# Attention, soft experts and a gated product in one kernel: the slot softmax in two parts, spread row steps, moved pair transposes, one held group of loads

## The chip, the cores and the metric

One core of one Trainium2 chip. The metric is the device time of one execution in microseconds, as the median of the runs. The kernel before runs in 278.32 us (3 runs, 277.98 to 278.52).

## What is computed

A linear attention with per-channel decay (4 batches, 8 heads, 768 steps, head size 48), whose output x is 3072 tokens x 384, goes through a soft mixture of 8 experts with 4 slots each and then through a gated product:

```python
for t in range(S):
    cur = einsum('bhd,bhe->bhde', u[None] * kt, vt)
    y[:, :, t] = einsum('bhd,bhde->bhe', rt, state + cur)
    state = wt[..., None] * state + einsum('bhd,bhe->bhde', kt, vt)
...
logits = x @ phi                                   # 3072 x 32
d = softmax of logits over the tokens (columns)
slot_input = (d.T @ x).reshape(E, S_per_e, D)
slot_out[e] = relu(slot_input[e] @ w1[e]) @ w2[e]
c = softmax of logits over the slots (rows)
y = c @ slot_out
out = ((y @ w_a) * (y @ w_b)) @ w_out
```

## The kernel before, in words

Work is tiled in 24 units n = 4q + b of 128 steps (q one of six groups of 128 steps, b the batch). Everything is fp32, and each engine has its own program, written out by hand, with semaphores between them.

**Attention.** TensorE (PE) runs a loop over q whose body is written out for b = 0 to 3. For a unit it does attend, the decay sums of the unit two ahead, carried_in (which completes x), the scores and the state product of the next unit (semaphore pe_kv), bonus_sums, in b = 0 the logits of the group before inside `pe.If(q > 0)`, bonus_back, keys_back and x_back (the transposed x, kept by ACT as xT). GpSimd (POOL) makes kk, rkT and z; ACT the logarithm of w (log_decay), the exps and most copies (keep_x, keep_xT); DVE rr, att, the states (next_state, with s_sum, and carry_state) and x (keep_x). SyncE issues every load, in the order of its program: three loads w, rk and v of a unit, each held by the semaphores of the buffer's last users, and between them the weights of experts 0 to 3 in pieces. Units 0 to 4 are loaded ahead of the loop (w and rk; v 0 to 2); in step n = 0 it loads w 5, rk 5 and v 3. Behind the attention it loads experts 4 and 5, then, by PE's progress (pe_h, pe_so), experts 6 and 7, w_a, w_b, w_out.

**Slot softmax.** logits(q) leaves the transposed logits of group q, 32 rows (slots) for each b, in lgT. After the last unit PE runs small filler products (keep_warm), x_back(23), logits(5) and turns lgT back (lg_bank). DVE takes the maximum over all tokens, PE turns and broadcasts it, DVE subtracts it (tok_parts, cshift_done), ACT exps it, and PE sums exps times x into A0: 24 slot sums of 385 columns (the last column is the sum of exps), semaphore pe_si. ACT keeps si_part, PE adds its four row groups with stack_id, DVE writes si_z.

**Row softmax.** DVE takes the row maxima of lg_bank and subtracts them into c_row, ACT exps (rexp_done) and copies half of each row behind it (the wrap), and DVE turns the row sums into row_scale.

**Pairs.** For each unit GpSimd multiplies c_row with its shifted self (pair_products: cc, cc_last), PE turns the products back (pairs_back, 4 transposes, every fourth unit one more for cc_last), and ACT (even units) or DVE (odd units) copies them out (keep_products) through three PSUM banks. pairs_back(0) stands behind the slot sums, pairs_back(1) behind the stack_id products, 2 and 3 behind hidden(0), and the rest behind the experts as cc_units says.

**Experts.** For e = 0 to 7 PE does hidden_back(e) (transposes, after ACT's Relu), hidden(e + 1), slots_out(e) and the pairs of cc_units[e]. Then slots_through w_a and w_b, the products qq of GpSimd and DVE, 12 terms of G, and the output products.

Line 996 of the profile is the helper that issues every product of PE; transposes have their own lines: 1041 bonus_back, 1072 keys_back, 1109 x_back, 1184 logits_back, 1215 pairs_back. In the profile's names, bank pairs are called cum, sc and xp, and xT lives in lg, c_row.

## Time and profile before

| | us |
|---|---|
| median of 3 runs | 278.32 |
| the profiled execution | 279.33 |
| its span, first to last instruction | 277.6 |
| PE busy in the span | 255.1 (92%) |
| DVE, ACT, POOL busy | 159.5, 136.3, 128.1 |
| mean granted clock | 0.982 |

The page gives busy time by engine, the span in 40 slices, the chain of work that ended last, groups of instructions and DMA issues; the other views answer for a stretch of time. All times within the execution are microseconds from the start of the span.
### The profile page before, as it was taken

To read this page: it belongs to the slowest core of one execution; us is meant where nothing else is said; L and a number is where in the kernel's file an instruction comes from. 1 tells how busy PE (TensorE), PEld (TensorE's weight loads), DVE (VectorE), ACT (ScalarE), POOL (GpSimd) and SP (SyncE) were. 2 spreads that over 40 slices of the span, in tenths; PEclk is the share of its full clock that TensorE was granted. 3 is DMA by queue.
4 is the path that set the end of the run, shared out by engine and by line. 5 is a ranking of instruction groups with operands and counts; after the bars stand their busy time and mean duration, and the time that the engine had idled before them with its cause. 6 is when DMAs were issued, how large, how long until landed. Compare 5 with 4: busy or idle time off the path is not lost.

```text
span 277.6 us, 12971 instructions
## 1 busy us (share of the span) xinstructions
PE 255.1 (92%) x5441; PEld 200.1 (72%) x5441; DVE 159.5 (57%) x351; ACT 136.3 (49%) x329; POOL 128.1 (46%) x144
## 2 busy tenths in 40 slices
PE   5839679999999999999999999979999899999995
PEld 4728568888888888877565554545555599999995
DVE  2243647897978978776632413399652784344410
ACT  4536558888888888733432221210000855545541
POOL 4745546786867868621898872066530000000000
PEclk9797999999999999999999999979999999999999
DMA  6963529999999999879659999700000022222222
GB/s 207 390 195 130 190 91 307 327 326 394 360 332 388 357 325 396 312 266 397 247 161 327 380 411 404 255 0 2 0 0 1 0 71 90 90 95 85 85 85 85
DMA packets 28490, 59.44 MB, mean 214 GB/s; under 512 B 2480, under 2 KB 21552, under 8 KB 28464
## 3 DMA queue, kind: packets, MB, share of 16 engines
q1 hardware_dynamic: 28464, 59.11, 59.8%
q8 instruction: 15, 0.25, 0.4%
q14 instruction: 11, 0.09, 0.1%
HBM read 54.38 MB, written 4.72 MB: 213 GB/s over the span
## 4 chain that ended last, share of the span: by engine, by line
PE 80%; POOL 5%; DVE 5%; issue 5%; ACT 4%; DMA 1%; POOLq 0%; ACTq 0%
PE bank L996 22%; PE cum L996 16%; PE xp L996 15%; PE sc L996 12%; PE bank L1072 5%; POOL kk L503 4%; PE bank L1109 3%; PE bank L1215 2%; ACT e_neg L582 2%; PE xp L1041 1%; PE xp L1215 1%; DMA w_in<-in_w_dram 1%; PE sc L1259 1%; DVE g_lo L956 1%; DVE c_lo L972 0%
## 5 line engine op out<-in xcount | busy, mean ns | idle before, releaser
L503 POOL TENSOR_TENSOR kk<-rk_in,e_neg 128x512 f32<-128x512 f32 x24 | 28.4, 1185 | 32.9 <-ACT e_neg L582 32.9
L996 PE MATMUL bank<-g_hi,c_hi 128*128 128x384 f32 x96 | 32.2, 335 | 0.8 <-DVE g_lo L956 0.8
L996 PE MATMUL bank<-g_lo,c_hi 128*128 128x384 f32 x96 | 32.1, 334 | 0.0
L996 PE MATMUL bank<-g_hi,c_lo 128*128 128x384 f32 x96 | 32.1, 334 | 0.0
L546 POOL TENSOR_TENSOR cc<-c_row 128x512 f32<-128x512 f32 x24 | 27.9, 1165 | 8.7 <-ACT c_row L665 5.1
L509 POOL TENSOR_TENSOR rkT<-rk_in 128x512 f32<-128x512 f32 x24 | 30.8, 1281 | 0.9 <-DMA rk_in<-in_rk_dram 0.9
L739 ACT ACTIVATE o_sb<-bank,row_scale 128x384 f32<-128x384 f32 x24 | 14.0, 582 | 27.5 <-PE bank L996 27.5
L564 POOL TENSOR_TENSOR q<-bT,aT 128x512 f32<-128x512 f32 (+1 forms) x12 | 16.3, 1358 | 21.2 <-DVE bT L915 11.2
L972 DVE TENSOR_TENSOR c_lo<-ccT_a,c_hi 128x512 fp32r<-128x512 f32 x18 | 12.4, 692 | 20.5 <-ACT c_hi L727 20.5
L516 POOL TENSOR_TENSOR z<-v_in,bon 128x384 f32<-128x384 f32 x24 | 20.0, 834 | 8.7 <-ACT bon L599 4.6
L582 ACT ACTIVATE e_neg<-cum 128x520 f32<-128x520 f32 x24 | 14.5, 603 | 14.4 <-PE cum L996 14.4
L996 PE MATMUL cum<-wo_sb,qq 128*128 128x384 f32 x48 | 19.2, 525 | 2.1 <-DVE qq L926 2.1
L803 DVE TENSOR_TENSOR att<-sc,mask 128x512 f32<-128x512 f32 x24 | 16.5, 689 | 7.2 <-PE sc L996 7.1
L996 PE MATMUL cum<-mask,lnw 64*64 64x65 f32 x768 | 18.1, 233 | 2.0 <-issue 1.6
L1072 PE MATMUL bank<-ident,kk 128*128 128x128 f32 x96 | 15.5, 282 | 4.5 <-POOL kk L503 2.0
L996 PEld LDWEIGHTS bank<-g_hi,c_hi 128*128 128x128 f32 x96 | 18.0, 188 | 1.5 <-DVE c_lo L972 1.5
L996 PE MATMUL sc<-rr,kk 64*64 64x64 f32 x768 | 17.5, 227 | 1.6 <-issue 1.6
L785 DVE TENSOR_TENSOR rr<-rk_in,cum 128x512 f32<-128x512 f32 x24 | 16.2, 677 | 3.3 <-ACT cum L587 3.3
L996 PEld LDWEIGHTS bank<-g_lo,c_hi 128*128 128x128 f32 x96 | 18.0, 188 | 0.0
L996 PEld LDWEIGHTS bank<-g_hi,c_lo 128*128 128x128 f32 x96 | 18.0, 188 | 0.0
L996 PE MATMUL sc<-wo_sb,qq 128*128 128x384 f32 x48 | 17.7, 492 | 0.0
L996 PEld LDWEIGHTS cum<-mask,lnw 64*64 64x64 f32 x768 | 15.3, 145 | 2.7 <-issue 2.7
(183 smaller groups left out, 599.3 us busy)
## 6 DMA issues: line engine op xcount, KB each, us to landing
rk_in<-in_rk_dram SPq DMA_DIRECT2D x24, 512.0 KB, 5.4
w_early<-in_moe_w_dram SPq DMA_DIRECT2D x12, 512.0 KB, 6.0
w_early<-in_moe_w_dram SPq DMA_DIRECT2D x8, 768.0 KB, 7.5
w_late<-in_moe_w_dram SPq DMA_DIRECT2D x4, 1536.0 KB, 10.0
w_early<-in_moe_w_dram SPq DMA_DIRECT2D x4, 1536.0 KB, 9.6
w_in<-in_w_dram SPq DMA_DIRECT2D x24, 192.0 KB, 4.6
v_in<-in_v_dram SPq DMA_DIRECT2D x24, 192.0 KB, 5.5
out_dram<-o_sb SPq DMA_DIRECT2D x24, 192.0 KB, 1.9
```

The costliest lines, as they stand in the source:

```text
L503: g.tensor_tensor(by_chunk(kk[:, n % 2]), by_chunk(rk_in[:, n % RKB, 1]), dec, ALU.mult).then_inc(kk_done, 1)
L509: g.tensor_tensor(rkT[:, n % 2], rk_in[:, n % RKB, 0], rk_in[:, n % RKB, 1], ALU.mult).then_inc(rk_done, 1)
L516: g.tensor_tensor(z[:, n % 2], v_in[:, n % VB], bon[:, n % 2].unsqueeze(2).to_broadcast([P, H, D]), ALU.mult).then_inc(z_done, 1)
L546: g.tensor_tensor(cc[:, b].rearrange("p (d i) -> p d i", i=NS), window(row, 0, 0, ND), window(row, 0, 1, ND), ALU.mult)
L564: g.tensor_tensor(q2[:, t % 2, (d - 1) * NS:].rearrange("p (d i) -> p d i", i=NS), slots_of(bT, t, ND + 1 - d), shifted(aT, t, d, ND + 1 - ...
L582: s.activation(e_neg[:, n % 2], cum, ACT.Exp, scale=-1.0).then_inc(e_neg_done, 1)
L739: s.activation(o_sb[:, b % B], bank[6 + b % 2][:, 0:DM], ACT.Copy, scale=row_scale[:, bass.ds(n, 1)]).then_inc(o_done, 1)
L785: ve.tensor_tensor(by_chunk(rr[:, n % 2]), by_chunk(rk_in[:, n % RKB, 0]), e_pos[:, :, :, 0:TC], ALU.mult).then_inc(rr_done, 1)
L803: ve.tensor_tensor(att, scores2, mask[:, 0:TC].unsqueeze(1).unsqueeze(1).to_broadcast([P, 2, HP, TC]), ALU.mult).then_inc(mask_done, 1)
L972: ve.tensor_tensor(c_lo[:, b % CB].rearrange("p a t -> p (a t)").unsqueeze(1), src, c_hi[:, b % CB].bitcast(F32).rearrange("p a t -> p (a ...
L996: return t_.matmul(o, lhsT, rhs, start=start, stop=stop, skip_group_check=True)
L1072: last = t_.transpose(YB[:, a * P:(a + 1) * P], kk[:, b % 2, a], ident[:, :])
```

## The change

The column softmax is split: groups 0 to 4 ("early") are exped in the transposed layout with the maximum M_E of each row (one slot of one batch), once logits(4) are there, group 5 ("late") with its own M_L. The exps are turned by PE and copied token-wise by ACT, and the slot sums run as early_sums(0) to (4) into A1 and one late sum into A0. When the true maximum of a slot is known, the factors F_E and F_L rescale the two sums, which DVE adds. Row maxima, subtraction, exps and wraps are done in two parts (16 units and 8), the four steps of row_scale are spread over experts 2 to 5, the pairs 0 to 3 stand further back, s_sum is left out for the last four units, whose sum no one reads, SyncE's step n = 0 waits for the state products of units 0 and 1, and the loads of expert 5 also wait for two transposes of exps, whose memory they overwrite. The buffers e_early, e_early_tok, e_late lie in rkT, si_z and lg.

```diff
+        M_E, NEG_E, M_L, NEG_L, M_ALL, F_E, F_L, SUM, INV = (small[:, i:i + 1] for i in range(9))
+        e_early = rkT.rearrange("p i a t -> p (i a t)")[:, 0:(NQ - 1) * P].rearrange("p (q t) -> p q t", t=P)
+        e_early_tok = si_z.rearrange("p k c -> p (k c)")[:, 0:(NQ - 1) * P].rearrange("p (n s) -> p n s", s=NS)
+        e_late = lg_flat[:, DM + P:DM + 2 * P]
+        e_late_tok = lg_flat[:, DM + 2 * P:DM + 3 * P].rearrange("p (n s) -> p n s", s=NS)
...
-        cc_units = [range(n, n + c) for n, c in ((4, 3), (7, 3), (10, 3), (13, 3), (16, 2), (18, 2), (20, 1), (21, 1))]
+        cc_units = [range(n, n + c) for n, c in ((1, 3), (4, 3), (7, 3), (10, 3), (13, 3), (16, 3), (19, 2), (21, 1))]
...
             for n in range(NT):
+                if n == 0:
+                    sp.wait_ge(pe_kv, 2)
                 if n + 5 < NT:
                     load_w_of(n + 5)
                     load_rk_of(n + 5)
...
             sp.wait_ge(pe_x, NT)
             sp.wait_ge(x_done, NT + AHEAD)
+            sp.wait_ge(pe_eT, 2)
             load_w1(5)
             load_w2(5)
...
-            pool.wait_ge(pe_logits, NQ)
-            pool.wait_ge(lgT_done, NQ + AHEAD)
+            pool.wait_ge(pe_si, 1)
             g.memset(si_z, 0.0).then_inc(zero_done, 1)
-            pool.wait_ge(rexp_done, 2)
             def pair_products(q, b):
                 n = q * B + b
+                if b == 0 and q in (0, 4):
+                    pool.wait_ge(rexp_done, 2 if q == 0 else 4)
                 if q > 0:
                     pool.wait_ge(pe_cc, (q - 1) * B + b + 1)
...
                 s.activation(xT[n % XTB], MB[:, 0:DM], ACT.Copy).then_inc(xT_done, 1)
+            def keep_exps(units, src, turned):
+                act.wait_ge(pe_eT, turned)
+                act.wait_ge(x_done, NT - 1 + AHEAD)
+                s.activation(e_early_tok[:, units], src.rearrange("p (n s) -> p n s", s=NS), ACT.Copy).then_inc(eT_done, 1)
...
                 if n + 1 < NT:
                     bonus_tokenwise(n + 1)
+                if n == NT - 1:
+                    keep_exps(slice(0, 4 * B), YB, 1)
+                    keep_exps(slice(4 * B, NT - B), KB[:, P:2 * P], 2)
                 keep_x(n)
                 if n + 2 < NT:
                     keys_tokenwise(n + 2)
                 keep_xT(n)
                 if n == NT - 3:
+                    act.wait_ge(lgT_done, NQ - 1 + AHEAD)
+                    act.wait_ge(cmax_done, 1)
+                    act.wait_ge(pe_bonT, NT)
+                    s.activation(e_early, lgT[:, 0:NQ - 1], ACT.Exp, bias=NEG_E).then_inc(cexp_done, 1)
+                if n == NT - 3:
                     act.sem_inc(bonT_done, 2)
+            act.wait_ge(pe_logits, NQ)
+            act.wait_ge(cmax_done, 2)
+            s.activation(e_late, logits_ps, ACT.Exp, bias=NEG_L).then_inc(cexp_done, 1)
             logits_out(NQ - 1)
...
-            for i, (units, _src) in enumerate(tok_parts):
-                act.wait_ge(cshift_done, i + 1)
-                s.activation(lg[:, units], lg[:, units], ACT.Exp).then_inc(cexp_done, 1)
-            act.wait_ge(rshift_done, 2)
-            s.activation(c_row[:, :, 0:NS], c_row[:, :, 0:NS], ACT.Exp).then_inc(rexp_done, 1)
-            act.wait_ge(rexp_done, 1)
-            s.activation(c_row[:, :, NS:DBL], c_row[:, :, 0:HALF], ACT.Copy).then_inc(rexp_done, 1)
+            def row_exps(part):
+                units = lg_parts[part]
+                act.wait_ge(rshift_done, part + 1)
+                s.activation(c_row[:, units, 0:NS], c_row[:, units, 0:NS], ACT.Exp).then_inc(rexp_done, 1)
+            def row_wraps(part):
+                units = lg_parts[part]
+                act.wait_ge(rexp_done, 2 * part + 1)
+                s.activation(c_row[:, units, NS:DBL], c_row[:, units, 0:HALF], ACT.Copy).then_inc(rexp_done, 1)
+            act.wait_ge(pe_eT, 3)
+            s.activation(e_late_tok, KB[:, 2 * P:3 * P].rearrange("p (n s) -> p n s", s=NS), ACT.Copy).then_inc(eT_done, 1)
+            row_exps(0)
+            act.wait_ge(pe_cbc, 1)
+            s.activation(F_E, RB[:, 0:1], ACT.Exp, bias=M_E, scale=-1.0)
+            s.activation(F_L, RB[:, 0:1], ACT.Exp, bias=M_L, scale=-1.0).then_inc(factors_done, 1)
             act.wait_ge(pe_si, 1)
-            s.activation(si_part[:, 0:2 * P], A0[:, 0:2 * P], ACT.Copy).then_inc(si_part_done, 1)
-            s.activation(si_part[:, 2 * P:XW], A0[:, 2 * P:XW], ACT.Copy).then_inc(si_part_done, 1)
+            act.wait_ge(factors_done, 1)
+            s.activation(si_part, A1[:, 0:XW], ACT.Copy, scale=F_E).then_inc(si_part_done, 1)
+            row_wraps(0)
...
+            row_exps(1)
+            row_wraps(1)
+            hidden_out(0)
             keep_products(0)
-            hidden_out(0)
-            keep_products(2)
             for e in range(E):
                 if e + 1 < E:
...
-            act.wait_ge(rscale_done, 1)
+            act.wait_ge(rscale_done, 4)
...
@@ -815,7 +858,11 @@
                     dve.wait_ge(sum_done, n - B + 1)
                 ve.tensor_tensor(s_odd[:, n % 2], kv2[:, 0], scaled(n, 0), ALU.mult).then_inc(s_odd_done, 1)
                 dve.wait_ge(s_odd_done, n + 1 + AHEAD)
-                ve.tensor_tensor(s_sum[:, n % 2], kv2[:, 1], s_odd[:, n % 2], ALU.add).then_inc(kv_read, 1)
+                if n < NT - B:
+                    ve.tensor_tensor(s_sum[:, n % 2], kv2[:, 1], s_odd[:, n % 2], ALU.add).then_inc(kv_read, 1)
+                else:
+                    dve.sem_inc(kv_read, 1)
...
-            dve.wait_ge(lgT_done, NQ - 1 + AHEAD)
-            ve.tensor_reduce(small[:, 1:2], lgT[:, 0:NQ - 1], mybir.AxisListType.XY, ALU.max).then_inc(cmax_done, 1)
-            dve.wait_ge(lgT_done, NQ + AHEAD)
-            link(ve.tensor_reduce(small[:, 2:3], lgT[:, NQ - 1], AX_X, ALU.max))
-            ve.tensor_tensor(small[:, 0:1], small[:, 1:2], small[:, 2:3], ALU.max).then_inc(cmax_done, 1)
-            dve.wait_ge(pe_lg, 2)
-            ve.tensor_reduce(row_max[:, 0:2 * B], lg_bank[0][:, 0:2 * B], AX_X, ALU.max)
+                if n == NT - 3:
+                    dve.wait_ge(lgT_done, NQ - 1 + AHEAD)
+                    link(ve.tensor_reduce(M_E, lgT[:, 0:NQ - 1], mybir.AxisListType.XY, ALU.max))
+                    ve.tensor_scalar(NEG_E, M_E, -1.0, None, ALU.mult).then_inc(cmax_done, 1)
+            def row_maxima(part):
+                units = lg_parts[part]
+                dve.wait_ge(pe_lg, part + 1)
+                link(ve.tensor_reduce(row_max[:, units], lg_bank[part], AX_X, ALU.max))
+            def row_shift(part):
+                units = lg_parts[part]
+                ve.tensor_tensor(c_row[:, units, 0:NS], lg_bank[part],
+                                 row_max[:, units].unsqueeze(2).to_broadcast([P, units.stop - units.start, NS]),
+                                 ALU.subtract).then_inc(rshift_done, 1)
+            row_maxima(0)
+            dve.wait_ge(pe_logits, NQ)
+            link(ve.tensor_reduce(M_L, logits_ps, AX_X, ALU.max))
+            ve.tensor_scalar(NEG_L, M_L, -1.0, None, ALU.mult).then_inc(cmax_done, 1)
+            ve.tensor_tensor(M_ALL, M_E, M_L, ALU.max).then_inc(cmax_done, 1)
+            row_shift(0)
             dve.wait_ge(pe_cmax, 1)
             ve.tensor_reduce(c_row_max[0:1], RB[0:1, 0:P].rearrange("p (b s) -> p s b", s=NS), AX_X, ALU.max).then_inc(cmax_row_done, 1)
-            ve.tensor_reduce(row_max[:, 2 * B:4 * B], lg_bank[0][:, 2 * B:4 * B], AX_X, ALU.max)
...
-            dve.wait_ge(rexp_done, 1)
-            link(ve.tensor_reduce(row_max[:, :], c_row[:, :, 0:NS], AX_X, ALU.add))
-            link(ve.tensor_scalar(row_max[:, :], row_max[:, :], 1e-9, None, ALU.add))
-            link(ve.reciprocal(row_max[:, :], row_max[:, :]))
-            ve.tensor_tensor(row_scale[:, :], row_max[:, :], row_max[:, :], ALU.mult).then_inc(rscale_done, 1)
+            dve.wait_ge(pe_si, 2)
+            dve.wait_ge(factors_done, 1)
+            dve.wait_ge(si_part_done, 1)
+            ve.scalar_tensor_tensor(si_part, A0[:, 0:XW], F_L, si_part, ALU.mult, ALU.add).then_inc(si_part_done, 1)
+            row_maxima(1)
+            row_shift(1)
+            def row_scales(step):
+                if step == 0:
+                    dve.wait_ge(rexp_done, 3)
+                    ve.tensor_reduce(row_max[:, :], c_row[:, :, 0:NS], AX_X, ALU.add).then_inc(rscale_done, 1)
+                elif step == 1:
+                    dve.wait_ge(rscale_done, 1)
+                    ve.tensor_scalar(row_max[:, :], row_max[:, :], 1e-9, None, ALU.add).then_inc(rscale_done, 1)
+                elif step == 2:
+                    dve.wait_ge(rscale_done, 2)
+                    ve.reciprocal(row_max[:, :], row_max[:, :]).then_inc(rscale_done, 1)
+                elif step == 3:
+                    dve.wait_ge(rscale_done, 3)
+                    ve.tensor_tensor(row_scale[:, :], row_max[:, :], row_max[:, :], ALU.mult).then_inc(rscale_done, 1)
...
-            keep_products(1)
-            keep_products(3)
+            link(ve.tensor_scalar(SUM, RB[:, 0:1], 1e-9, None, ALU.add))
+            ve.reciprocal(INV, SUM).then_inc(slot_scale_done, 1)
             for e in range(E):
                 dve.wait_ge(pe_hT, e + 1)
                 if e >= 2:
                     dve.wait_ge(pe_so, e - 1)
                 ve.tensor_copy(hT[:, e % 2].rearrange("p c s -> p (c s)"), bank[2 + e % 2][:, 0:FG]).then_inc(hT_done, 1)
+                row_scales(e - 2)
...
-            keep_warm(5)
-            x_back(NQ - 1, B - 1)
-            keep_warm(3)
-            logits(NQ - 1, NT)
...
-            pe.wait_ge(lgT_done, NQ - 1 + AHEAD)
+            def slot_sums(q, dst, exps, start, stop):
+                pe.wait_ge(x_kept, (q + 1) * B)
+                for b in range(B):
+                    last = mm(dst[NS * b:NS * (b + 1), 0:XW], exps[:, b], x_sb[:, q * B + b], start=start, stop=stop)
+                return last
+            def early_sums(q):
+                pe.wait_ge(eT_done, 1 if q < 4 else 2)
+                return slot_sums(q, A1, e_early_tok[:, q * B:(q + 1) * B], q == 0, q == NQ - 2)
+            pe.wait_ge(cexp_done, 1)
             for q in range(4):
+                last = t_.transpose(YB[:, q * P:(q + 1) * P], e_early[:, q], ident[:, :])
+            last.then_inc(pe_eT, 1)
+            pe.wait_ge(kv_read, NT + AHEAD)
+            t_.transpose(KB[:, P:2 * P], e_early[:, 4], ident[:, :]).then_inc(pe_eT, 1)
+            for q in range(NQ - 1):
                 last = logits_back(q)
             last.then_inc(pe_lg, 1)
-            logits_back(4)
+            x_back(NQ - 1, B - 1)
+            early_sums(0)
+            logits(NQ - 1, NT)
+            early_sums(1)
+            early_sums(2)
+            pe.wait_ge(cmax_done, 3)
+            t_.transpose(RB[0:1, 0:P], M_ALL, ident[:, :]).then_inc(pe_cmax, 1)
+            pe.wait_ge(cexp_done, 2)
+            pe.wait_ge(eT_done, 2)
+            t_.transpose(KB[:, 2 * P:3 * P], e_late, ident[:, :]).then_inc(pe_eT, 1)
+            early_sums(3)
+            pe.wait_ge(cmax_row_done, 1)
+            for g in range(4):
+                last = mm(RB[NS * g:NS * (g + 1), 0:1], c_row_max[0:1], ones[0:1, 0:1])
+            last.then_inc(pe_cbc, 1)
+            early_sums(4).then_inc(pe_si, 1)
+            pe.wait_ge(eT_done, 3)
             pe.wait_ge(lgT_done, NQ + AHEAD)
-            logits_back(5).then_inc(pe_lg, 1)
-            keep_warm(2)
-            pe.wait_ge(cmax_done, 2)
-            t_.transpose(RB[0:1, 0:P], small[:, 0:1], ident[:, :]).then_inc(pe_cmax, 1)
-            keep_warm(2)
-            pe.wait_ge(cmax_row_done, 1)
-            mm(KB[:, 0:NS], ones[0:1, :], c_row_max[0:1]).then_inc(pe_cbc, 1)
-            keep_warm(3)
+            slot_sums(NQ - 1, A0, e_late_tok, True, True).then_inc(pe_si, 1)
+            logits_back(NQ - 1).then_inc(pe_lg, 1)
+            for _i in range(2):
+                mm(YB[:, 0:P], ones[:, :], ones[:, :])
...
-            pe.wait_ge(x_kept, NT)
-            for q in range(NQ):
-                pe.wait_ge(cexp_done, 1 if q == 0 else 2 if q < 4 else 3)
-                for b in range(B):
-                    last = mm(A0[NS * b:NS * (b + 1), 0:XW], lg[:, q * B + b], x_sb[:, q * B + b], start=q == 0, stop=q == NQ - 1)
-            last.then_inc(pe_si, 1)
-            pairs_back(0)
-            pe.wait_ge(si_part_done, 1)
-            for kt in range(2):
-                mm(C1[:, kt * NS:(kt + 1) * NS], si_part[:, kt * P:(kt + 1) * P], stack_id[:, :])
             pe.wait_ge(si_part_done, 2)
-            mm(C1[:, 2 * NS:3 * NS], si_part[:, 2 * P:3 * P], stack_id[:, :]).then_inc(pe_siT, 1)
+            for kt in range(KT):
+                last = mm(KB[:, kt * NS:(kt + 1) * NS], si_part[:, kt * P:(kt + 1) * P], stack_id[:, :])
+            last.then_inc(pe_siT, 1)
             for g in range(4):
                 last = mm(RB[NS * g:NS * (g + 1), 0:1], stack_id[:, :], si_part[:, DM:XW])
             last.then_inc(pe_sisum, 1)
-            pairs_back(1)
             pe.wait_ge(siz_done, 1)
...
             hidden(0)
-            pairs_back(2)
-            pairs_back(3)
+            pairs_back(0)
             for e in range(E):
                 hidden_back(e)
```

## Rows read from the trace of the kernel before

**Rows 1.** Page, part 4: shares of the chain that ended last
```profile
PE 80%; POOL 5%; DVE 5%; issue 5%; ACT 4%; DMA 1%; POOLq 0%; ACTq 0%
```

**Rows 2.** Chain that ended last, 12 to 45 us: start us, us, what
```profile
17.12 3.83 issue
...
22.10 1.04 PE xp L996 x32
...
24.86 1.33 PE sc L996 x60
...
28.50 0.38 issue
...
31.94 1.77 issue
...
36.55 1.59 issue
...
42.05 0.93 PE sc L996 x62
```

**Rows 3.** DMA queues, 16 to 21 us: packets, MB, share of 16 engines
```profile
q8 instruction: 1, 0.02, 3.7%
```

**Rows 4.** DMA queues, 31 to 33.8 us
```profile
q8 instruction: 1, 0.02, 2.1%
```

**Rows 5.** SyncE's queue by time, 0 to 60 us: start us, us, op
```profile
11.54 3.21 SPq L390 DMA_DIRECT2D w_in<-in_w_dram  x2
14.86 0.37 SPq L385 DMA_DIRECT2D rk_in<-in_rk_dram  x1
...
17.87 1.85 SPq L385 DMA_DIRECT2D rk_in<-in_rk_dram  x1
```

**Rows 6.** Busy time by stretch: us, PE, PEld, DVE, ACT, POOL, clock, DMA
```profile
22.70:26.00 3.30, 3.30 (x147) 3.27 (x140) 1.03 (x3) 1.73 (x5) 1.12 (x1) 0.62 0.03 10
```

**Rows 7.** PE by time, 119 to 138 us: start us, us, what, releaser
```profile
124.76 0.55 PE L1109 MATMUL bank<-ident,x_odd 128*128 128x128 f32 x3
...
129.98 4.09 PE L996 MATMUL xp<-x_sb,lg 128*32 128x385 f32 x48 [0.18 <-ACT lg L661]
...
135.09 0.75 PE L996 MATMUL cum<-stack_id,lg 128*128 128x32 f32 x6
```

**Rows 8.** Chain that ended last, 123 to 140 us
```profile
126.80 0.81 PE cum L1184 x6
...
136.60 1.43 PE cum L996 x24
```

**Rows 9.** DVE by time, 117.5 to 138 us
```profile
127.16 0.29 DVE L843 TENSOR_REDUCE small<-lgT 128x1 f32<-128x128 f32 x1 [1.73 <-ACT lgT L619]
```

**Rows 10.** Groups by line, DVE: us busy, mean ns of one
```profile
L956 DVE TENSOR_TENSOR g_lo<-cum,g_hi 128x384 fp32r<-128x384 f32 x2 | 1.0, 548 | 0.0
```

**Rows 11.** ACT by time, 117.5 to 140 us
```profile
138.10 0.38 ACT L682 ACTIVATE lg<-cum 128x256 f32<-128x256 f32 x1 [2.21 <-PE cum L996]
```

**Rows 12.** Chain that ended last, 139 to 170 us
```profile
139.53 1.43 PE cum L996 x24
...
143.93 1.43 PE cum L996 x24
...
148.96 1.43 PE cum L996 x24
...
162.50 1.43 PE cum L996 x24
...
166.57 1.43 PE cum L996 x24
```

**Rows 13.** GpSimd by time, 117.5 to 160 us
```profile
133.18 1.14 POOL L546 TENSOR_TENSOR cc<-c_row 128x512 f32<-128x512 f32 x1 [5.12 <-ACT c_row L665]
...
152.35 1.15 POOL L546 TENSOR_TENSOR cc<-c_row 128x512 f32<-128x512 f32 x1 [0.70 <-PE xp L1215]
```

**Rows 14.** PE by time, 168 to 187 us
```profile
182.38 2.90 PE L996 MATMUL cum<-wo_sb,qq 128*128 128x384 f32 x4 [2.06 <-DVE qq L926]
```

24 lines of the change are left out of this document (6 added, 18 removed).

## Prediction

> **What bounds the kernel now.** I read the page's chain first, then the chain by time in three stretches, and for each gap in it the view that explains it. TensorE (PE) carries 80% of the chain that ended last, and 5% is "issue", time in which it waited for nothing that the profile shows [rows 1]. So a change pays where it fills or shortens a gap in PE's chain, or takes work from it. Three stretches matter.
>
> The start, 12 to 45 us. While the attention loop runs through its body for the first time, PE stops four times for "issue" [rows 2]. The longest follows bonus_sums(2): an ACT copy and then 3.83 us of nothing, until PE goes on at 20.95 us, 4.2 us after its last matmul. The semaphores of the next operation, bonus_back(1), were all raised before 17 us. What runs then is one packet of the queue q8, which carries instructions: 3.7% of 16 engines over 5 us, thus 0.037 x 16 x 5 = 2.96 us for 16 KB [rows 3]. Around the stop at 31.94 us the same packet takes 0.021 x 16 x 2.8 = 0.94 us [rows 4], and that stop is 1.77 us, the one at 36.55 us 1.59 us [rows 2]. I read the stops as PE waiting for its own code, and the first one as stretched by the transfers beside it: SyncE had issued w 5 (the second of the two w loads of the first row), rk 5, w 6 and rk 6 from about 14.4 us on [rows 5]. It stands where the loop skips its If (q > 0).
>
> The stop costs twice. In 22.70 to 26.00 us the granted clock is 0.62 [rows 6], a mix of the two levels 1.2 and 2.4 GHz, after PE had done nothing until 20.95 us and then only transposes. The score and state products of unit 2 take 1.33 us there and 0.93 us at full clock [rows 2].
>
> The middle, 123.5 to 136.6 us. After the last unit PE has only fillers, x_back, logits(5), and its first slot sum waits until 129.98 us, for a chain PE, DVE, ACT over the column maximum; the 24 slot sums (48 records) then take 4.09 us [rows 7], and hidden(0) starts at 136.53 us (136.60 in the chain) [rows 8]. The experts' stretch, 139 to 170 us, is PE without real gaps; its hidden products start at 139.53, 143.93, 148.96 and so on [rows 12].
>
> **The hold of the loads.** SyncE now waits for pe_kv 2 before w 5. State product 1 ends at about 16.4 us. Behind it on the queue stand w 5, rk 5, v 3, w 6, rk 6, v 4; one issue takes about 0.4 us [rows 5], so they go out from 16.5 to 18.7 us. Their users come much later (ln of w 5 at 25.3 us, keys of unit 5 after 35 us), so lateness costs nothing. When code is wanted, near 16.5 us, the queues are empty; then the packet takes 0.96 us instead of 2.96, and PE resumes at 18.95. Gain 2.0 us, between 0 (the packet is slow for another reason, or the held loads meet it all the same) and 4.2 - 1.77 = 2.4.
> The clock: PE idles 2.2 us instead of 4.2 and matmuls start at 20.0 instead of 22.0 us. The shorter stops of 1.77 and 1.59 us were followed by no low stretch, so I take it that the clock stays. Unit 2's four product groups, from 22.10 to 26.20 us, took 4.1 us; by 0.93/1.33 they take 2.9 at most: 1.2 us, 1.5 with the attend and decay groups, which shrink more. From that I take off the next code block, which the slow clock now hides and a fast PE will meet, as the stop of 0.38 us [rows 2]: 1.5 - 0.4 = 1.1 us, between 0 and 1.5. Sum of the start: 2.0 + 1.1 = 3.1 us.
> The Trainium skill, Runtime: NRT & Kernel Launch, Instruction fetch mechanics, says that an engine's code comes in 16 KiB blocks by a DMA queue that its sequencer drives, that this is mostly hidden, but that a taken branch out of the fetched window waits for its block. The trace agrees on the branch (3.83 us at the skipped If). By the rule of the hidden crossing nothing would come off for the next block and the forecast below would be 0.4 us lower; the stops of 0.38, 1.77 and 1.59 us, at no branch, speak against it [rows 2].
>
> **The slot softmax in two parts.** Exps of groups 0 to 4 use their own maximum M_E per slot row, those of group 5 another, M_L, and the two sums are combined with factors. So most slot sums no longer wait for the last logits. Step by step, on the clock of the trace of before.
> Unit 21: DVE reduces 640 columns (0.81 us), negates, and ACT exps them. DVE is free from 119.1 us as s_sum is dropped for the last four units (0.36 us each), and must be back at 120.16 for keep_x(22); 119.1 + 0.81 + 0.2 = 120.1. That fits within 0.1 us, which I charge. ACT idles from 119.3 to 121.3 us, and the exp of 640 columns takes 0.7.
> Units 22, 23: the fillers of 123.53 us become 5 transposes of exps and 5 of logits. Six such transposes take 0.81 us [rows 8], so ten end near 124.7, when x_back starts anyway (124.76 [rows 7]). The ACT copies of the turned exps (0.60 + 0.28) start at 124.2, and keep_x and keep_xT of unit 23 end within 0.1 us of before. Cost 0.
> logits(5) ends at 126.63 as before. early_sums(0) fits into the wait ahead of it, where three fillers were. Five of six groups of sums are left, 4.09/6 = 0.68 us each [rows 7], with two transposes (0.2) and four one-row products (0.2): 126.63 + 3.41 + 0.4 = 130.45. Beside them DVE takes M_L (0.29 us [rows 9]), the negative, M_ALL, row_shift(0) and the slot maxima: done by 128.6 us; ACT exps group 5 at 127.4, turns it, has both factors by 129.6 and scales the early sum by 130.5. None is later than PE.
> Then DVE combines: 385 columns from PSUM and SBUF, nearest row 0.55 us [rows 10]. If it has to wait for the pair product that GpSimd then runs, up to 1.14 us more [rows 13]; I take 0.55, since DVE's operations with one operand in PSUM showed no such wait. That gives 131.15. From the first of the stack_id products to hidden(0) it was 135.09 [rows 7] to 136.53 us with some 0.4 us of pairs_back(1) on the path between; without it 1.1. hidden(0) starts at 132.3, 4.2 us earlier. Row step 1 (two DVE operations, 0.8 us) ends at 132.1 and is just covered; without that cover it costs up to 0.4.
>
> **Moved pair transposes.** Units 0 and 1 now come back behind hidden(0). Before, hidden_back(0) stood 2.5 us behind hidden(0)'s start (two pairs, one cc_last). Now one pair stands there, and the Relu binds: 1.43 [rows 8] + 0.07 + 0.38 [rows 11] + 0.1 = 2.0, so 0.5 us is won. Of the groups behind experts 0 to 6, before (4 to 6) to (20), the periods were 4.40 (143.93 - 139.53), 5.03, 4.94, 4.63, 3.97, 4.07, 3.53. Now they are of 3, 3, 3, 3, 3, 3 and 2 units: 4.45, 4.40, 5.03, 4.94, 4.63, 4.40, 4.07, that is 31.9 for 30.6 [rows 12]. Cost 1.35 us, net 0.85, near two units of 0.44.
> GpSimd must keep ahead. Its first product starts when the first part of the row exps is wrapped, 130.7 instead of 133.18 us [rows 13], at 1.32 us a unit. Unit 3 ends at 136.0 and is wanted at 138, unit 10 at 146.3 and wanted at 151; before, it was GpSimd that waited for PE from 152.35 on [rows 13]. The memset of si_z, now behind the early sums, ends at 130.7 and costs nothing.
> The spread row_scale steps (up to 0.95 us of DVE each) lie between a hT copy and the next pair copy, where DVE idles 2 to 3 us. Nobody needs them before the output.
> The expert loads 5 wait for two transposes near 124.2 us and went out at 124.8: nothing. The loads of experts 6 and 7, w_a, w_b, w_out are issued off PE's progress, which at their points is 4 to 5 us earlier, against 3.2 at their use.
> Sum of the middle: 4.2 + 0.5 - 1.35 - 0.1 = 3.2 us.
>
> **The sum.** 3.1 + 3.2 = 6.3 us. The profiled execution took 279.33 us (277.6 span and 1.7 around it), 1.0 above the median of the runs, 278.32; the same edit gives 273.0 for it and **272.0 us** for the median. One unknown is kept in the range: at 182.38 us PE starts the G products at the low clock after 2 us of idling, 2.90 us for the first four records [rows 14], about 1.45 at full clock. It can stay away with the new timing, for some 1.2 us less; I leave it.
>
> **Rivals.** Partial hold: the packet is still slowed, or the clock falls anyway, or the held loads, bunched from 18 to 23 us, stretch the next block. Then the start gives 0.5 to 2, and the time is 273.1 to 274.6, say 274.0. Speaks for it: the hold opens only at the moment at which the code is wanted. Against: between the issue of a load and its first bytes about 1 us passes.
> The hold does nothing (the slow packet has another cause, such as the jump itself): only the middle's 3.2 is left, 275.1. For it: other code packets ran at 1 us in full traffic.
> The middle is mis-sized: the combine waits for GpSimd, pair copies hold the three banks. 1.1 + 1 us of 3.2 go: about 274.0.
> The clock falls in the middle: fillers that were matmuls are gone and 13 transposes in a row stand there. The only low stretches seen followed 2 us or more of idling. If it fell, 4.09 us of sums at the score products' ratio 1.33/0.93 cost 1.8 more: 273.8.
> Slower: the bunched loads sit in front of the next code blocks as w 5 and rk 5 did before the first. One stretched block costs 2.96 - 0.94 = 2.0 us. Four blocks follow; if the first gains nothing and two are stretched, 4.0 outweighs the middle's 3.2, and with three the result is 278.3 - 3.2 + 6.0 = 281.1. The held loads would have to be in flight at 21, 24 and 28 us; they are gone by 23.
>
> **Chances.** Forecast 0.46; partial hold 0.21; hold does nothing 0.12; middle mis-sized 0.06; clock falls 0.06; slower 0.06; gains of start and middle lost in a later wait, no change, 0.03. The range from 270.0 (0.4 us more from the packet, 0.4 from the next block hidden after all, 1.2 from the G products at full clock) to 275.5 (hold nothing, DVE's row step uncovered) leaves out the slower case, no change and the tails. Within 0.2% (0.56 us) is about what a measurement of this kernel can't tell from no change. Faster 0.91, same 0.03, slower 0.06.
>
> **What would show it.** Right: the first stop about 2.2 us and its q8 packet near 1 us; the clock at 1.00 in the next 5 us; PE's first expert product 7 to 7.5 us earlier in the span; no PE gap over 0.8 us between 125 us and the experts; expert periods as listed. Wrong: a stop over 3 us; a new stop of 2 us or more before 45 us; DVE's combine over 1 us; PE waiting for cc_last in experts 0 to 3; a low clock after the loop.

## The result

| | before | changed |
|---|---|---|
| median, us | 278.55 (20 runs, 275.95 to 281.25) | 276.0 (20 runs, 274.2 to 280.57) |
| profiled execution, us | 279.33 | 274.91 |
| its span, us | 277.6 | 273.2 |

The ratio is 0.991, with a 95% interval of 0.9883 to 0.9937: faster by 2.55 us in the medians, where 6.3 were forecast, and outside the range of 270.0 to 275.5. (0.2 us of the miss is the kernel before itself, whose first three runs had a median of 278.32.) The profiled execution fell from 279.33 to 274.91 us, which is more than the medians did; that single pair would have made the forecast look nearly right. (The ratios here and below compare undisturbed runs of each kernel alone, so one can differ from that of the two medians beside it.)

The page of the changed kernel: span, busy time, the granted clock in 40 slices, and the chain's shares, which answer to [rows 1].

```profile
span 273.2 us, 12959 instructions
...
PE 252.5 (92%) x5427; PEld 196.8 (72%) x5427; DVE 158.8 (58%) x345; ACT 137.7 (50%) x334; POOL 128.4 (47%) x144
...
PEclk9999979999999999999999999999999999999999
...
PE 80%; issue 5%; DVE 5%; POOL 4%; ACT 4%; DMA 1%; POOLq 0%; DVEq 0%; ACTq 0%
```

PE still carries 80% of the chain and issue is still 5%, although the change was to take issue out of the start. In the changed kernel the helper of the products is line 1059, and bonus_back, keys_back, x_back, pairs_back are 1104, 1135, 1172, 1301.

The span is best split at four points: the start of unit 4's attend, DVE's last operation on x of unit 23, the start of hidden(0), and the start of the G products.

| | before | changed | forecast of the step |
|---|---|---|---|
| span's start to unit 4 | 40.44 | 39.72 (-0.72) | -3.1 |
| unit 4 to x of unit 23 | 83.91 | 84.01 (+0.10) | +0.1 |
| x of unit 23 to hidden(0) | 12.18 | 8.46 (-3.72) | -4.2 |
| hidden(0) to G | 45.85 | 46.89 (+1.04) | +0.85 |
| G to the end | 95.22 | 94.12 (-1.10) | 0 (1.2 less possible) |

The middle came nearly as worked out. The start gave 0.7 us of 3.1. And G's products ran at full clock here, a chance that the forecast had left out of its sum.

**The start after.** The chain that ended last of the changed kernel, 12 to 45 us (start us, us, what), against [rows 2]:

```profile
17.77 1.42 issue
...
21.36 0.45 PE xp L1059 x32
...
21.95 2.31 issue
...
31.02 1.77 issue
35.28 0.83 PE xp L1059 x32
...
36.77 0.65 issue
```

SyncE's queue by time, 5 to 36 us, against [rows 5]:

```profile
11.36 6.08 SPq L399 DMA_DIRECT2D w_in<-in_w_dram  x2
17.55 0.41 SPq L394 DMA_DIRECT2D rk_in<-in_rk_dram  x1
...
19.02 0.36 SPq L394 DMA_DIRECT2D rk_in<-in_rk_dram  x1
```

Busy time by stretch of the changed kernel (us, PE, PEld, DVE, ACT, POOL, clock, DMA share, GB/s):

```profile
19.00:21.00 2.00, 1.81 (x60) 1.68 (x64) 0.43 (x2) 1.46 (x4) 0.83 (x1) 1.00 0.93 317
21.00:25.00 4.00, 1.69 (x115) 1.56 (x106) 1.07 (x3) 1.69 (x4) 2.39 (x2) 1.00 0.87 293
32.00:37.00 5.00, 3.98 (x123) 3.40 (x123) 1.46 (x4) 2.61 (x6) 1.32 (x2) 0.68 0.44 151
```

In this execution the hold did what was said of it: the first stop is 1.42 us instead of 3.83 and the clock stays at 1.00 behind it. But the loads that were held go out from 17.1 us on (w 5 is the second of the first row's two) and fill the queues to 317 and 293 GB/s from 19 to 25 us, and there, amid the score products of unit 2, stands a stop of 2.31 us where there had been none: the 24.86 1.33 of [rows 2] are these products, without a gap. (The stop of 0.38 in [rows 2] stands further on, in the decay sums, and is 0.28 us at 27.68 here.) The low clock is not gone either: it now stands in 32 to 37 us (0.68), behind the stop of 1.77 us, where unit 3's carried_in products take 0.83 us for the 0.46 of the kernel before:

```profile
35.62 0.46 PE xp L996 x30
```

**The middle after.** PE by time, 123 to 136 us, against [rows 7, 8]:

```profile
124.15 0.55 PE L1172 MATMUL bank<-ident,x_odd 128*128 128x128 f32 x3
...
125.97 1.50 PE L1059 MATMUL xp<-x_sb,si_z 128*32 128x385 f32 x16
...
129.34 0.83 PE L1059 MATMUL xp<-x_sb,lg 128*32 128x385 f32 x8
...
130.99 0.85 PE L1059 MATMUL sc<-stack_id,lg 128*128 128x32 f32 x6
...
132.19 1.50 PE L1059 MATMUL cum<-w_early,si_z 128*32 128x256 f32 x24 [0.18 <-DVE si_z L946]
```

ACT and DVE in the same stretch:

```profile
129.59 0.58 ACT L709 ACTIVATE lg<-xp,small 128x385 f32<-128x385 f32 x1 [0.37 <-PE xp L1059]
```

```profile
126.31 0.29 DVE L904 TENSOR_REDUCE small<-xp 128x1 f32<-128x128 f32 x1 [1.40 <-PE xp L1059]
...
130.31 0.62 DVE L914 SCALAR_TENSOR_TENSOR lg<-xp,small,lg 128x385 f32<-128x385 f32 x1 [2.32 <-PE xp L1059]
```

The first slot sums start at 124.62 us, 0.5 us behind the start of x_back, where it was 5.2 us before; PE has no gap until the combine; DVE's combine is released by the late sum (129.34 + 0.83) and by ACT's scaled early sum (129.59 + 0.58), both ending at 130.17.

### The profile page after: what moved, and what is told of

The parts are those of the page before. It is cut to its first block, busy times and chain, and to the rows that moved or that the text cites. A ratio compares the mean times of both kernels' runs of the same rounds, so it can differ in the third digit from the quotient of the medians.

```text
span 273.2 us, 12959 instructions
## 1 busy us (share of the span) xinstructions
PE 252.5 (92%) x5427; PEld 196.8 (72%) x5427; DVE 158.8 (58%) x345; ACT 137.7 (50%) x334; POOL 128.4 (47%) x144
## 4 chain that ended last, share of the span: by engine, by line
PE 80%; issue 5%; DVE 5%; POOL 4%; ACT 4%; DMA 1%; POOLq 0%; DVEq 0%; ACTq 0%
PE bank L1059 21%; PE xp L1059 17%; PE cum L1059 16%; PE sc L1059 11%; PE bank L1135 5%; POOL kk L516 4%; PE bank L1172 3%; ACT e_neg L596 2%; PE bank L1301 2%; PE xp L1104 2%; PE xp L1301 1%; DMA w_in<-in_w_dram 1%; PE sc L1336 1%; DVE qq L989 1%; DVE qq L985 1%
## 5 line engine op out<-in xcount | busy, mean ns | idle before, releaser
L578 POOL TENSOR_TENSOR q<-bT,aT 128x512 f32<-128x512 f32 (+1 forms) x12 | 16.6, 1385 | 18.2 <-DVE qq L989 9.2
L1135 PE MATMUL bank<-ident,kk 128*128 128x128 f32 x96 | 16.2, 292 | 4.5 <-POOL kk L516 2.0
L1059 PE MATMUL cum<-wo_sb,qq 128*128 128x384 f32 x48 | 17.9, 496 | 2.3 <-DVE qq L989 2.3
L1059 PE MATMUL cum<-mask,lnw 64*64 64x65 f32 x768 | 18.2, 234 | 1.3 <-issue 0.9
L1059 PEld LDWEIGHTS sc<-rr,kk 64*64 64x64 f32 x768 | 15.0, 141 | 3.7 <-issue 3.7
```

Source lines behind the costliest of these rows:

```text
L578: g.tensor_tensor(q2[:, t % 2, (d - 1) * NS:].rearrange("p (d i) -> p d i", i=NS), slots_of(bT, t, ND + 1 - d), shifted(aT, t, d, ND + 1 - ...
L1059: return t_.matmul(o, lhsT, rhs, start=start, stop=stop, skip_group_check=True)
L1135: last = t_.transpose(YB[:, a * P:(a + 1) * P], kk[:, b % 2, a], ident[:, :])
```

## The experiments

Two questions were open: whether the hold is worth anything, and if not, where its gain goes; and whether the middle's 2.7 us stands by itself. Theory: the hold takes traffic from the first code block and hands it to the next ones. Rivals: the hold gains about 1 us in most executions and this was a poor one; or the first stop has nothing to do with the traffic.

### The hold alone, in the kernel before

```diff
             for n in range(NT):
+                if n == 0:
+                    sp.wait_ge(pe_kv, 2)
```

> The kernel before with one edit: SyncE waits for the state products of units 0 and 1 ahead of w 5, rk 5, v 3. Theory now (the hold frees the first code block and puts its transfers in front of the next one): the stop at bonus_back(1) falls from 4.2 to about 1.8 us, and a stop of 2 to 2.5 us appears at the scores of unit 2, so the time changes by 0 to -1.0 us. The prediction's reading: -3.1 us. Rival (the hold does nothing): stop of 4.2 us stays, time within 0.3 us.

Measured: 279.16 us against 278.43 (12 and 19 runs), ratio 1.0019 (0.9985 to 1.0053). In the profile (chain, 12 to 45 us) the first stop is again short, but two things didn't come as expected. The stop at the scores of unit 2 is 0.46 us and not 2 to 2.5. And the clock fell all the same: 0.66 in the 5 us behind the first stop, as without a hold, and again at 34.7 us:

```profile
18.92 1.42 issue
...
21.64 1.04 PE xp L998 x32
...
24.62 0.46 issue
...
32.12 1.77 issue
...
34.66 0.98 PE xp L998 x32
```

This execution reached unit 0's attend late (14.62 us for 13.02, ahead of what the hold touches), and went from there to unit 4's in 25.64 us for 27.42. Read alone it would speak for a gain of 1.8 us; the 12 runs show none.

### The changed kernel without the hold

```diff
             for n in range(NT):
-                if n == 0:
-                    sp.wait_ge(pe_kv, 2)
```

> The changed kernel without the hold. Theory: all of the lasting gain comes from the middle, -2.7 us against the kernel before (-3.2 by the prediction), so this one is 275.8 us against 278.5, within 1 us of the changed kernel; its trace has the 4.2 us stop again. By the prediction's reading it would be 3.1 us slower than the changed kernel.

> The changed kernel without the hold, for more runs and a second profile of its start. Theory: the hold makes no difference to the median (276.6 without, 276.0 and 277.5 with): within 0.7 us of 276.3, and a first stop between 2.5 and 4 us again, which the hold does shorten. By the prediction's reading it would be 279.

Measured: 276.56 and 276.4 us (8 and 6 runs; before 278.43 and 278.4), ratios 0.9908 (0.9876 to 0.994) and 0.9862 (0.9801 to 0.9923). That is all of the changed kernel's 0.991. Unit 4 starts at 39.61 and 40.22 us; with the hold it is 39.72, and 42.03 and 42.54 in the two profiles of the next section. The chain of the first of them, 12 to 45 us:

```profile
17.13 2.63 issue
...
23.93 0.42 issue
...
31.39 1.49 issue
```

Here a long first stop is followed by a short second one (0.42), in the changed kernel a short first one (1.42) by a long second one (2.31); the hold alone, with 1.42 and 0.46, shows that the second need not be long. The stretch of 21 to 25 us now carries 70 GB/s instead of 293, at a clock of 0.76 instead of 1.00:

```profile
21.00:25.00 4.00, 3.58 (x150) 3.11 (x151) 1.07 (x3) 2.63 (x6) 1.20 (x2) 0.76 0.20 70
```

### The changed kernel again

> The changed kernel, unaltered, for a second profile beside the others. Its 20 runs lay in two groups, near 275 and near 278.3 us. Theory: the slower group pays in the start, where a code packet is late or slow; a profile of it would show stops of over 3 us again before 45 us and the same middle as the first profile (hidden(0) 9.3 us behind the end of the loop). Rival: the middle or the experts' stretch differs, by a stop of 2 to 3 us there.

> The changed kernel once more, on the same chip as the next two. Theory: 276.7 us as the mean of 26 runs so far has it, within 0.7.

Nothing is edited. 277.52 us (6 runs, 273.38 to 278.38; ratio 0.9873, 0.9809 to 0.9937) and 276.1 (12 runs, 274.09 to 278.89; ratio 0.9915, 0.9874 to 0.9956). All 38 runs of the changed kernel have a median of 276.2 us, the 14 runs without the hold one of 276.5: their means, 276.6 and 276.2, stand the other way round. What the hold is worth can't be told from nothing. The two profiled executions here took 278.38 and 278.89 us. Their middles are those of the first profile to 0.02 us (8.46 and 46.88), unit 4 starts at 42.03 and 42.54 us instead of 39.72, and G to the end took 95.3 us instead of 94.1. What differs between the profiled executions of this one kernel lies at these two places. The theory had the place right but not its form: no stop is over 3 us, and the stops sum to 7.0, 7.7 and 8.6 us in the three.

### A second hold, both, and three

```diff
                 if n == 0:
                     sp.wait_ge(pe_kv, 2)
+                if n == 1:
+                    sp.wait_ge(pe_kv, 3)
```

> The changed kernel with a second hold: SyncE waits for the state product of unit 2 ahead of w 6, rk 6, v 4. Theory: with only 0.9 MB instead of 1.8 MB released at the first hold, the code block wanted near 21 us is asked for with less in front of it, and the stop of 2.3 us at the scores of unit 2 shrinks to 1.3 us or less: 1 us faster than the changed kernel. Rival (that stop has nothing to do with the transfers): it stays at 2.3 us and the time doesn't move.

> The changed kernel with the second hold, for more runs: it was at 275.1 us (6 runs), the changed kernel at 276.0 and 277.5, without a hold 276.6 and 276.4. Theory (a hold only reshuffles): 276.0 to 276.8. Rival (it is really a better order): 275.4 or less.

> Two holds. If the two-hold kernel is really better than the changed one: 275.4 us within 0.5 (mean of 18 runs so far) and at least 0.7 under the changed kernel of this call. If its 275.4 was luck of the first stops: the same as the changed kernel within 0.5 us.

The second hold alone has only the wait at n == 1 in the changed kernel; the third variant waits in steps 0 to 2:

```diff
-                if n == 0:
-                    sp.wait_ge(pe_kv, 2)
+                if n <= 2:
+                    sp.wait_ge(pe_kv, n + 2)
```

> The changed kernel with the hold moved one step back: w 5, rk 5, v 3 go out at once, w 6, rk 6, v 4 wait for the state product of unit 2. Theory: first stop 2.6 to 4 us as without a hold, stop at the scores of unit 2 under 0.5 us as without a hold, time 276.4 within 0.6 us. Rival (the second hold is what made the kernel with two holds fast): 275.2.

> The loads of steps 0, 1 and 2 each wait for the state product of units 1, 2 and 3. Theory (each step's loads released behind the next block's request spare that block): the stop near 31 us, 3.1 and 2.9 us with two holds, falls under 2 us, 274.5 us. Rival (what is spared at one block is paid at the next): 275 to 277 us and a longer stop near 36 us.

Measured, with ratio to before: both holds 275.13 (0.9866, 0.9833 to 0.99; 6 runs), 275.27 (0.9917, 0.9877 to 0.9957; 12) and 276.07 us (0.9904, 0.9868 to 0.994; 12); the second alone 277.48 (0.9929, 0.9867 to 0.9991); three 276.64 (0.9927, 0.9893 to 0.996). On the chip of the last runs the kernel with both holds and the changed one are equal (276.07 and 276.1). The second hold alone was expected at 276.4 within 0.6 and came out 1.1 slower, three holds at 274.5. What the profiles show is plainer than the times. From the chain, 12 to 45 us, with both holds (the second of the three), with the second hold alone, and with three:

```profile
17.61 1.79 issue
...
23.24 0.34 issue
...
30.63 2.86 issue
```

```profile
17.76 2.98 issue
...
31.25 3.68 issue
```

```profile
17.82 1.95 issue
...
22.53 1.48 issue
...
30.78 1.22 issue
...
36.19 2.68 issue
```

With the second hold the stop near 31 us is 3.14, 2.86, 3.69 and 3.68 us in its four profiles; in the ten without it (the three-fold hold left aside) it is 0.1 to 2.3, and 1.77, 0.09 and 1.20 in the three of the changed kernel. The stop at 22 to 24 us, 2.31, 1.39 and 2.03 in those three, is 1.76, 0.34, 0.41 and none. With three it is short (1.22), and the stop near 36 us is 2.68; the three profiles of the changed kernel have 0.65, 2.69 and 1.86 there, so of the third hold they show no price and no gain. The first hold shortens the stop right behind it, and the second lengthens the one near 31 us.

### Only rk 5 and what is behind it held

```diff
-                if n == 0:
-                    sp.wait_ge(pe_kv, 2)
                 if n + 5 < NT:
                     load_w_of(n + 5)
+                    if n == 0:
+                        sp.wait_ge(pe_kv, 2)
                     load_rk_of(n + 5)
```

> The changed kernel with only rk 5 and what follows it held, w 5 going out before. Theory: w 5 is 192 KB and early enough to be through before the code block is wanted, so the first stop is 1.4 to 2 us as with the full hold, 192 KB fewer meet the next block, and the time is that of the changed kernel within 0.6 us (276.5).

Measured: 276.7 us (12 runs; ratio 0.9946, 0.9897 to 0.9995). First stop 1.95 us, then 0.79, 1.10, 0.67 and 2.41: w 5 in front makes no difference that these runs can tell.

### Less traffic, without and with the hold

Here the loads of w, rk and v of units 4 to 9 bring only an eighth of their columns, so the attention works on wrong data from unit 4 on; the number and kind of instructions is unchanged.

```diff
-                sp.dma_start(rk_in[:, n % RKB].rearrange("p i a t -> p (i a t)"), rk[n])
+                cut = slice(0, 128 if 4 <= n <= 9 else 1024)
+                sp.dma_start(rk_in[:, n % RKB].rearrange("p i a t -> p (i a t)")[:, cut], rk[n][:, cut])
```

> The changed kernel without the hold, and with the loads of w, rk and v of units 4 to 9 cut to an eighth of their columns (the rest of these tiles stays what it was, so that part of the attention is left out). It asks what the stops of PE in the first 45 us owe to transfers. Theory (part of each stop is a code block that waits or runs slowly among the loads): the stop at bonus_back(1) falls to about 1.7 us without any hold, none is over 2 us, their sum falls from 5.5 to 8 us to about 4.5 us, and the time is 1 to 2 us under the one without the hold (276.6). Rival (the stops are the price of running through new code and have nothing to do with loads): sum and time stay.

> The changed kernel with its hold and with the loads of w, rk and v of units 4 to 9 cut to an eighth (part of the attention is left out). Theory (the hold only moves when transfers meet code blocks, so without transfers it does nothing, and its later cost goes too): first stop 1.4 to 2 us, stop at the scores of unit 2 under 0.5 us, time within 0.6 us of the one with light loads and no hold (272.5). Rival (the hold costs by itself, by late data): slower than that by 1 us or more.

Measured: 272.55 us without the hold (ratio 0.9788, 0.9745 to 0.9831), 272.44 with it (0.982, 0.9753 to 0.9887), 6 runs each: about 4 us less than the same kernels with whole loads, where 1 to 2 were expected, and the hold makes no difference (with it the stop at the scores of unit 2 is 0.66 us, where under 0.5 was expected). The chain of the first, 12 to 45 us:

```profile
17.51 1.89 issue
...
29.65 0.66 issue
...
33.15 1.04 issue
```

Its first stop is as short without the hold as it is with the hold in full traffic, and in the five profiles with full traffic and no hold in step 0 it was 2.63 us or more. So the traffic does stretch that stop, and the rival that it has nothing to do with it falls. Unit 4 starts at 36.49 and 36.06 us. Between unit 0's attend and unit 4's lie 22.97 us, against 26.27 in the changed kernel with whole loads and no hold; 1.5 of these 3.3 us are in the stops (5.53 us of pieces over 0.2 us there, 4.00 here). Most of the other 1.8 us is clock: behind the stop near 31 us the last transposes and unit 3's attend, decay and carried_in products take 3.56 us with whole loads (33.16 to 36.72 us, low clock) and 2.10 with light ones (full clock). So what the traffic costs here is the stops and the low clock behind them.

### The pairs' places

The changed kernel with the pair transposes in their old places, and the kernel before with them moved (PE's part; keep_products moves with it on ACT and DVE):

```diff
-        cc_units = [range(n, n + c) for n, c in ((1, 3), (4, 3), (7, 3), (10, 3), (13, 3), (16, 3), (19, 2), (21, 1))]
+        cc_units = [range(n, n + c) for n, c in ((4, 3), (7, 3), (10, 3), (13, 3), (16, 2), (18, 2), (20, 1), (21, 1))]
...
+            pairs_back(0)
+            pairs_back(1)
             pe.wait_ge(siz_done, 1)
...
             hidden(0)
-            pairs_back(0)
+            pairs_back(2)
+            pairs_back(3)
```

> The changed kernel with the pairs where the kernel before had them: units 0 and 1 ahead of hidden(0), 2 and 3 behind it, the groups from 4 on. Theory (GpSimd's products are not there yet): PE waits ahead of hidden(0) for the product of unit 1, which is there 11.2 - 1.7 us behind x of unit 23, so hidden(0) starts 1.7 us later, 1.0 us of which the lighter experts' stretch gives back: +0.6 us. If the moved pairs were worth nothing: 0.

```diff
-            pairs_back(0)
             pe.wait_ge(si_part_done, 1)
...
-            pairs_back(1)
             pe.wait_ge(siz_done, 1)
...
             hidden(0)
-            pairs_back(2)
-            pairs_back(3)
+            pairs_back(0)
```

> The kernel before with the moved pairs alone. Theory: hidden(0) starts 0.6 us earlier and the gap behind it is 0.5 us shorter, the experts' stretch takes 1.6 us more: +0.5 us, in the trace 45.85 + 0.5 + 0.6 = 46.9 us from hidden(0) to the first G product. The move has its value only together with the split softmax.

Measured: 277.79 us (10 runs; ratio 0.9964, 0.9927 to 1.0002) and 279.68 (10 runs; 1.0032, 0.9998 to 1.0066). With the old places PE, having had the slot sums early, waits for GpSimd's first products ahead of hidden(0):

```profile
131.92 0.66 PE L1304 MATMUL xp<-ident,cc 128*128 128x128 f32 x4
133.23 0.66 PE L1304 MATMUL bank<-ident,cc 128*128 128x128 f32 x4 [0.65 <-POOL cc_last L562]
133.81 1.50 PE L1062 MATMUL cum<-w_early,si_z 128*32 128x256 f32 x24
```

From x of unit 23 to hidden(0) it took 10.12 us (8.46 with the move), and 45.89 from there to G (46.89): the move gains 0.66 us net. In the kernel before it takes 11.54 and 46.87 for 12.18 and 45.85: the move loses 0.38, since two of the four pairs had stood in waits of PE. The medians differ by more than that (1.6 us to the 276.2 of the changed kernel, 1.3 us to the 278.4 of the kernel before on that chip), and these profiles don't show where.

## Why the prediction was right or wrong

**The hold, forecast 3.1 us, is the step that failed.** In the one profile of the result its two halves were seen as forecast, and they were still worth nothing. "The packet takes 0.96 us instead of 2.96, and PE resumes at 18.95": it resumed at 19.19, after 1.42 us of issue. Over all profiles that piece is 3.83, 2.63, 2.79, 3.31 and 2.98 us without a hold in step 0 (mean 3.1) and 1.42 to 1.99 with one (nine profiles, mean 1.75). So the effect on this stop is 1.4 us in the mean; the 3.83 that I priced was the longest of five, and 2.0 was a size off one profile. "I take it that the clock stays": in the 5 us behind the first stop the granted clock was 1.00 in four of these nine profiles with a hold and 0.50 to 0.66 in the other five; without one it was 0.50 to 0.69 in all five. So the 1.1 us for the clock was at best a matter of luck, and in the result's profile the low stretch only came later. What failed besides is the sentence on the next code block, for which 0.4 us was taken off, and the one that the held loads "are gone by 23": the stretch of 21 to 25 us still ran at 293 GB/s, and the block wanted at 21.95 us waited 2.31 us. Between unit 0's attend and unit 4's it took 26.11, 29.37, 29.32, 25.64 and 27.19 us with this hold (the changed kernel three times, the hold alone, the old pair places) and 27.42, 26.27, 26.86 and 29.53 without one (the kernel before, the changed kernel without the hold twice, the pairs alone): 27.53 and 27.52 in the mean, nothing. A stop of 2 us or more before 45 us had been named as a sign of being wrong. Of the rivals, partial hold had the mechanism, held loads in the way of the next block, and "the hold does nothing" the size: 275.1 us, or 275.7 with the middle as it came out, for 276.0 measured. The ground for "gone by 23" was the issue times alone. The two units' loads are 2 x (192 + 512 + 192) KB, 1.8 MB, which at the 300 GB/s of these stretches take 6 us: from about 18 to 24 us. That sum could have been made before.

**The code packets, one by one.** The traces also hold when each 16 KB packet of q8 started and how long it took, and this settles what the shares of the queue left open. In 16 of the 17 profiles PE resumed at bonus_back(1) 1.59 to 1.62 us behind the end of its packet, in the other (the first without the hold) 1.27. In the changed kernel the packet ran from 16.67 to 17.59 us and PE went on at 19.19; in the kernel before, from 16.42 to 19.35, and 20.95. So the reading that PE waits there for its code stands. But a slow packet, the mechanism that the prediction priced, is only half of it: of the five profiles without a hold in step 0 two had a slow one (2.93 and 2.02 us), and in the other three it took 0.92 to 0.94 us and started late, 0.3 to 0.8 us after the stop had begun. In the second profile of the kernel without the hold the loads alone took 100.5% of the 16 engines from 16 to 18.2 us, and the packet of q8 started at 18.29.

The next packet, the one for the scores of unit 2, shows where the hold's gain goes. From PE's resumption at bonus_back(1) to the start of this packet it takes 0.83 and 0.92 us with light loads, 2.55 to 3.04 us in the five profiles with this hold alone and full traffic, 1.88 to 2.09 us with two or three holds (four profiles), and 0.92 to 2.78 us without a hold in step 0 (mean 1.74, five profiles). In full traffic the packet itself takes 0.96 to 1.08 us, so it isn't slow, it is late, and latest where this hold has just let 1.8 MB of loads go. Whether PE then stops depends on how fast it gets there. In the result's profile, at full clock, it stood for 2.31 us; in the hold alone and with the old pair places the clock was low (0.66 and 0.50), and PE stood for 0.46 us and not at all, as its slower products cover the wait.

The Trainium skill, Runtime: NRT & Kernel Launch, Instruction fetch mechanics, calls the crossing of a code block mostly hidden. The runs decide against it for this stretch: the 2.31 us in the middle of unit 2's scores stand at no branch, and all profiles have such stops, with a sum of 4.0 to 9.0 us from 12 to 45 us (pieces of over 0.2 us).

**The middle, forecast 3.2 us, was right in mechanism and 0.6 too high.** In every profile with the split softmax and the moved pairs, it is 8.46 + 46.88, against 12.18 + 45.85: 2.7 us, or 2.6 with the 0.10 us that the loop takes longer. By its terms:
- The 0.1 charged for unit 21's exps: 0.10, in the loop.
- hidden(0), forecast 4.2 earlier: 3.72. From the end of logits(5) (125.97) to that of the late sum (130.17) PE took 4.2 us where 3.8 was forecast: the two transposes and the one-row products between the sums, with the pipeline's end, took 0.8 us and not 0.4. The combine took 0.62 instead of 0.55, and from stack_id to hidden(0) it was 1.2 for 1.1.
- The combine beside GpSimd: 0.62 us, from 130.31 to 130.93. GpSimd's pair product started at 130.56, 0.08 us behind the wrap that it needs (130.07 + 0.41), so neither engine waited for the other; a combine that comes second, the case priced at 1.14 us, was not seen. The Trainium skill, GPSIMD Engine Reference, Specifications, names contention for DVE instructions with two SBUF inputs; this one has an operand in PSUM, and the row agrees.
- The gap behind hidden(0), forecast 0.5 shorter: 3.00 to 2.45 us, 0.55.
- The groups of pairs, forecast 1.35 more: 1.59. The chain of the changed kernel, 130 to 170 us, against [rows 12]:

```profile
134.64 1.43 PE cum L1059 x24
...
138.82 0.24 PE bank L1306
...
139.28 1.43 PE cum L1059 x24
...
143.68 1.43 PE cum L1059 x24
...
148.71 1.43 PE cum L1059 x24
```

The periods are 4.64, 4.40, 5.03, 4.93, 4.64, 4.40 us; forecast were 4.45, 4.40, 5.03, 4.94, 4.63, 4.40. The forecast of the first misses the extra transpose of unit 3, 0.24 us, which every fourth unit has. Behind the sixth it is 16.40 us from hidden(7) to G for 15.81, 0.59 more, where the seventh period was forecast 0.54 longer.

**What was costed at nothing** left no trace in the sum above: the transposes in the fillers' place, the memset at 129.61 us, the spread row steps, the expert loads. DVE's work for unit 21's exps just fitted: its negation ended 0.04 us ahead of x of unit 22 (119.34 + 0.15 and 119.53). The granted clock is 1.00 from the end of the loop to G in every profile, so that rival falls, as does the slower one.

```profile
119.34 0.15 DVE L889 TENSOR_SCALAR small<-small 128x1 f32<-128x1 f32 x1
119.53 0.36 DVE L838 TENSOR_TENSOR c_row<-xp,z 64x192 f32<-64x192 f32 x1
```

**G's clock** [rows 14]. The first four records took 1.53 us for 2.90:

```profile
179.08 1.53 PE L1059 MATMUL cum<-wo_sb,qq 128*128 128x384 f32 x4 [2.06 <-DVE qq L989]
```

PE had idled 2.06 us before both. From G to the end it is 94.1 us in 7 of the 17 profiled executions and 95.2 to 95.3 in 10, and the same kernel shows both. All five without any hold show the longer one, and of the twelve with one or more holds seven the shorter. The medians with and without the hold don't confirm a link; it is open.

**Why the profiled pair differed by more than the medians.** Of its 4.4 us the middle gave 2.6 (with the 0.10 of the loop), G's clock 1.1 and the start 0.7. The last two differ from one execution to the next of the same kernel, the middle doesn't, and its 2.6 us are what the medians' 2.55 amount to.

**What stays open**: why a packet starts when it does, beyond its being late behind loads; why the clock falls behind a stop of 1.42 us in one execution and not in another; why the first pass differs by 3 us between executions of one kernel; and whether both holds are worth 0.5 us (their 30 runs have a median of 275.6, the changed kernel's 38 one of 276.2, but where both had 12 runs on one chip they were equal). No version tried is clearly faster than the changed kernel with the whole computation done.

## What to carry to other kernels

A stall of which one profile gives the length is a draw: take it from several executions before you price it, and set the profiled gain against the medians, part by part. Delaying transfers so that one short critical transfer passes first can move the collision to the next such transfer; before such a hold, divide the held bytes by the measured rate and look what is due until they are through. What lasted here was structural: five of six groups of sums no longer wait for the last logits, and work of a producer that isn't ready (the pairs) moved behind the step that can go ahead.

## What was not expected of the hardware

- PE's stops in its first pass sum to 4.9 to 9.0 us in the fifteen profiles with full traffic, and for one and the same kernel to 7.0, 7.7 and 8.6 us.
- A code packet can be short and its stop long, because it starts late. In the changed kernel the packet in 21 to 25 us took 0.016 x 16 x 4 = 1.0 us, and PE stood for 2.31: it started at 21.91 us, ended at 22.90, and PE went on 1.36 us later. In the 5 us around the first stop of the kernel before it took 2.96 us [rows 3]. The queues of the changed kernel, 21 to 25 us:

```profile
q1 hardware_dynamic: 599, 1.16, 85.9%
q8 instruction: 1, 0.02, 1.6%
```

- An idle time of 2.06 us in front of the same products was followed by the low clock in one execution and by the full one in another.
- Taking seven eighths of six units' loads away gained 4 us, although the queues of the kernel before were busy for only 63% of the time from 5 to 45 us.
